# Dynamic convolution with a gated MLP: from tile 5 on, VectorE and SBUF transfers turn the tiles instead of TensorE

**Trace summary.** The page is one execution under the profiler, slowest core; times in us unless marked ns, Lnnn a source line. Parts: engine busy times, 40 slices in busy tenths (PEclk is TensorE's granted clock), DMA queues, the critical chain, the costliest instruction groups (busy, mean ns, idle before and its releaser), DMA issues.

```text
span 1376.5 us, 19798 instructions
## 1 busy us (share of the span) xinstructions
PE 1351.8 (98%) x7120; PEld 1178.8 (86%) x7120; DVE 1004.5 (73%) x1457; ACT 603.0 (44%) x982; POOL 0.7 (0%) x6
## 2 busy tenths in 40 slices
PE   5999999999999999999999999999999999999998
PEld 3888888888888888888888888888888888888887
DVE  8876767777777777767777677776777777687753
ACT  4444444444443444535345443444444445344443
POOL 0000000000000000000000000000000000000000
PEclk9999999999999999999999999999999999999999
DMA  7001102011020100102010020110201102010000
GB/s 224 14 35 48 40 0 75 11 47 40 0 75 11 58 28 31 44 11 75 11 43 32 11 75 11 47 40 0 75 11 47 40 5 70 11 68 12 12 0 24
DMA packets 16185, 52.25 MB, mean 38 GB/s; under 512 B 1840, under 2 KB 6956, under 8 KB 16168
## 3 DMA queue, kind: packets, MB, share of 16 engines
q1 hardware_dynamic: 16070, 51.72, 10.9%
q10 hardware_dynamic: 98, 0.30, 0.1%
HBM read 39.43 MB, written 12.58 MB: 38 GB/s over the span
## 4 chain that ended last, share of the span: by engine, by line
PE 97%; DVE 1%; ACT 1%; DMA 0%; issue 0%; ACTq 0%; DVEq 0%
PE up_ps L630 64%; PE y_ps L642 21%; PE y_ps L645 10%; PE turn_ps L607 1%; PE turn_ps L610 1%; DVE tap_x L199 0%; DVE acc L204 0%; DMA x_in<-in_x_dram 0%; DVE hid L466 0%; DVE a_lo L450 0%; ACT h_hi L330 0%; ACT w_hi L346 0%; ACT sig L325 0%; ACT y_parts L340 0%; PE y_ps L653 0%
## 5 line engine op out<-in xcount | busy, mean ns | idle before, releaser
L466 DVE TENSOR_TENSOR hid<-up_ps,sig 128x512 f32<-128x512 f32 x384 | 265.6, 692 | 287.4 <-PE up_ps L630 124.9
L642 PE MATMUL y_ps<-w_parts,h_hi 128*128 128x384 f32 x1536 | 461.4, 356 | 0.0
L330 ACT CAST h_hi<-hid 128x512 fp32r<-128x512 f32 x384 | 238.9, 622 | 445.0 <-DVE hid L466 445.0
L645 PE MATMUL y_ps<-w_parts,h_lo 128*128 128x192 f32 x1536 | 385.1, 251 | 0.0
L325 ACT ACTIVATE sig<-up_ps 128x512 f32<-128x512 f32 x384 | 230.1, 599 | 269.7 <-PE up_ps L630 269.5
L470 DVE TENSOR_TENSOR h_lo<-hid,h_hi 128x512 fp32r<-128x512 f32 x384 | 264.4, 689 | 70.5 <-ACT h_hi L330 67.8
L630 PE MATMUL up_ps<-a_hi,w_hi 128*128 128x512 f32 x768 | 310.1, 404 | 1.8 <-ACT sig L325 1.3
L645 PEld LDWEIGHTS y_ps<-w_parts,h_lo 128*128 128x128 f32 x1536 | 292.4, 190 | 13.9
L630 PE MATMUL up_ps<-a_rem,w_hi 128*128 128x512 f32 x768 | 303.6, 395 | 0.4 <-DVE a_rem L457 0.4
L630 PE MATMUL up_ps<-a_hi,w_lo 128*128 128x512 f32 x768 | 302.0, 393 | 0.0
L630 PE MATMUL up_ps<-a_lo,w_hi 128*128 128x512 f32 x768 | 301.6, 393 | 0.0
(11 more groups left out here) (38 smaller groups left out, 345.6 us busy)
## 6 DMA issues: line engine op xcount, KB each, us to landing
x_in<-in_x_dram SPq DMA_DIRECT2D x30, 960.0 KB
out_dram<-y SPq DMA_DIRECT2D x31, 384.0 KB, 2.4
gen<-in_weight_gen_dram SPq DMA_DIRECT2D x15, 224.0 KB, 2.5
w_raw<-in_moe_w_out_dram SPq DMA_DIRECT2D x1, 1152.0 KB, 6.4
w_raw<-in_moe_w_gate_dram SPq DMA_DIRECT2D x6, 128.0 KB, 6.4
w_raw<-in_moe_w_val_dram SPq DMA_DIRECT2D x6, 128.0 KB, 6.7
x_in<-in_x_dram SPq DMA_DIRECT2D x1, 768.0 KB
w_raw<-in_moe_w_gate_dram SPq DMA_DIRECT2D x2, 256.0 KB, 6.6
```

The lines of the kernel that those rows point to most:

```text
L330: act.copy(h_hi[k % HB][:], hid[k % 2][:]).then_inc(h_hi_done, 1)
L466: dve.tensor_tensor(hid[k % 2][:], val_ps(k)[:], sig[k % 2][:], ALU.mult).then_inc(hid_done, 1)
L642: pe.matmul(y_ps[:, b, 0:2 * D], h_hi[k % HB][:, cols], w2_parts[:, j].rearrange("p a d -> p (a d)"), start=(j == 0), stop=False, skip_gro ...
L645: mm = pe.matmul(y_ps[:, b, 0:D], h_lo[k % HB][:, cols], w2_parts[:, j, 0], start=False, stop=(j == FC - 1), skip_group_check=True)
```

**Old kernel.**

- median of 3 runs: 1378.84 us
- profiled execution, its own time: 1378.28 us
- its span: 1376.5 us
- TensorE (PE) busy: 1351.8 us, 98%
- VectorE (DVE) busy: 1004.5 us, 73%
- ScalarE (ACT) busy: 603.0 us, 44%
- granted TensorE clock, mean: 0.999
- chain that ended last: PE 97%, DVE 1%, ACT 1%
- DMA packets: 16185, 52.25 MB, 10.9% of 16 engines on SyncE's queue

**Task.**

```python
w = exp(weight_gen - max(weight_gen, axis=-1))
w = w / (sum(w, axis=-1) + 1e-9)                       # [B, S, 8, 7]
x_pad = concatenate([zeros(B, 6, D), x], axis=1)
attn = einsum('bshk,bskhg->bshg', w, windows_of_7(x_pad)).reshape(B * S, D)
gate = 1 / (1 + exp(-(attn @ w_gate)))                 # [16384, 1536]
out = (gate * (attn @ w_val)) @ w_out                  # [16384, 192]
```

**Change tried.** For tiles 5 to 31 TensorE's six transposes go. VectorE turns `attn_main` and `attn_rem` in 32x32 blocks within SBUF (`flip`); 16 and 8 transfers, issued by SyncE, move the blocks into `turned_main` and `turned_rem`; the splits read these instead of PSUM. The convolution of a tile begins at unit 8 of one tile and ends at unit 4 of the next, the flips are at unit 5, the splits stay at units 9 and 10. Loads and stores of SyncE are put in the order of this plan, and the exponential goes from unit 7 to unit 3. In pair 0 the softmax takes a whole pair at once, the exponential's table is loaded by a first instruction on one column (`spark`), the high parts of the up weights are made in six pieces, the first gate and value matmuls are interleaved (`first_up`), and the remainder is turned within the last unit of a tile, between gate and value.

```diff
     TURN = FC - 3
+    BY_DMA = 5
+    BLK = 32
+    MAIN_DMAS = (P // BLK) ** 2
+    REM_DMAS = (P // BLK) * (REM // BLK)
     TURN_FIRST = FC - 2
-    EXP_AT = 7
+    EXP_AT = 3
+    EXP_AT_SECOND = 7
...
         def turn_at(pair, half):
-            return TURN_FIRST if isinstance(pair, int) and pair == 0 else TURN + half
+            return (TURN_FIRST if isinstance(pair, int) and pair == 0 else TURN) + half
...
+            def shuffle(pair, i):
+                n = dma_tile(pair, i)
+                sp.wait_ge(a_lo_done, APARTS * (2 * pair + i))
+                sp.wait_ge(flip_done, 2 * n + 1)
+                for q in range(P // BLK):
+                    for c in range(P // BLK):
+                        sp.dma_start(turned_main[c * BLK:(c + 1) * BLK].rearrange("p (b q j) -> p b q j", b=TI, j=BLK)[:, :, q],
+                                     flip_main[q * BLK:(q + 1) * BLK].rearrange("p (b c j) -> p b c j", b=TI, j=BLK)[:, :, c])\
+                            .then_inc(main_landed, 16)
+                sp.wait_ge(flip_done, 2 * n + 2)
+                for q in range(P // BLK):
+                    for c in range(REM // BLK):
+                        sp.dma_start(turned_rem[c * BLK:(c + 1) * BLK].rearrange("p (b q j) -> p b q j", b=TI, j=BLK)[:, :, q],
+                                     flip_rem[q * BLK:(q + 1) * BLK].rearrange("p (b c j) -> p b c j", b=TI, j=BLK)[:, :, c])\
+                            .then_inc(rem_landed, 16)
+            def pair_steps(pair):
...
+                store(pair - 1, 1)
+                shuffle(pair, 1)
+                if there(1):
+                    load_x(pair, 1)
+                store(pair, 0)
+                if there(1):
+                    shuffle(pair + 1, 0)
+                if there(2):
+                    load_x(pair + 1, 0)
+                if there(3):
+                    load_gen(pair + 3)
...
             def a_parts_hi(pair, i, half):
+                if by_dma(pair, i):
+                    n = dma_tile(pair, i)
+                    if half == 0:
+                        act.wait_ge(main_landed, 16 * MAIN_DMAS * (n + 1))
+                        act.copy(a_hi[i][:], turned_main[:]).then_inc(a_hi_done, 1)
+                    else:
+                        act.wait_ge(rem_landed, 16 * REM_DMAS * (n + 1))
+                        act.copy(a_rem[i][0:REM], turned_rem[:]).then_inc(a_hi_done, APARTS - 1)
+                    return
...
+            def flip(pair, i, half):
+                n = dma_tile(pair, i)
+                dve.wait_ge(conv_step, CONV * (2 * pair + i + 1))
+                if half == 0:
+                    wait(dve, main_landed, 16 * MAIN_DMAS * n)
+                    dve.transpose(flip_main[:], attn_main[:].rearrange("p i d -> p (i d)")).then_inc(flip_done, 1)
+                else:
+                    wait(dve, rem_landed, 16 * REM_DMAS * n)
+                    dve.transpose(flip_rem[:], attn_rem[:].rearrange("p i d -> p (i d)")).then_inc(flip_done, 1)
+
             def a_parts_lo(pair, i, half):
+                if by_dma(pair, i):
+                    if half == 0:
+                        dve.wait_ge(a_hi_done, done + 1)
+                        dve.tensor_tensor(a_lo[i][:], turned_main[:], a_hi[i][:].bitcast(F32), ALU.subtract)\
+                            .then_inc(a_lo_done, 1)
+                    else:
+                        dve.wait_ge(a_hi_done, done + APARTS)
+                        dve.tensor_tensor(a_rem[i][REM:P], turned_rem[:], a_rem[i][0:REM].bitcast(F32),
+                                          ALU.subtract).then_inc(a_lo_done, APARTS - 1)
+                    return
...
+            STEADY_LATE, STEADY_EARLY = [0] * 8 + [1, 1, 1, 2], [2, 2, 2, 1, 2]
...
+            def fill_steady(pair, i, j):
...
+                if i == 0 or there(1):
+                    for n in placed(STEADY_EARLY, j, LATE):
+                        yield "conv next", n
+                if j == ADD_AT:
+                    yield "add", i
+                if j == 5 and (i == 0 or there(1)):
+                    yield "flip", 0
+                    yield "flip", 1
+                if i == 0 and there(1):
+                    for step in {5: (0,), 6: (1, 2), 7: (3,)}.get(j, ()):
+                        yield "softmax", step
+                if i == 1 and there(2):
+                    if j == 6:
+                        yield "maximum", pair + 2
+                    if j == 7:
+                        yield "less", pair + 2
+                if there(1):
+                    for n in placed(STEADY_LATE, j):
+                        yield "conv after", n
...
+            def first_up():
+                pe.wait_ge(a_hi_done, 1)
+                for g in range(2):
+                    up_half(0, 0, 0, g, range(2))
+                pe.wait_ge(a_lo_done, 1)
+                for g in range(2):
+                    up_half(0, 0, 0, g, range(2, 3))
+                pe.wait_ge(a_lo_done, APARTS)
+                for g in range(2):
+                    up_half(0, 0, 0, g, range(3, 5))
...
+                        up_half(2 * FC * pair + ahead, (ahead // FC) % 2, ahead, 0)
+                        if first and ahead == FC - 1:
+                            turn(0, 1, 1)
+                        if first and ahead == 2 * FC - 1:
+                            turn(1, 0, 1)
+                        up_half(2 * FC * pair + ahead, (ahead // FC) % 2, ahead, 1)
+                    for half in range(1 if first else 2):
+                        if ahead == turn_at(pair, half) and not by_dma(pair, 1):
                             turn(pair, 1, half)
+                        elif ahead == FC + turn_at(pair, half) and not by_dma(pair + 1, 0):
                             turn(pair + 1, 0, half)
```

More of the change, by code:

```diff
@@ L78, in dynamic_conv_glu_kernel @@
         w2_parts = sb("w2_parts", [P, FC, 2, D], F32R)
+        spark = sb("spark", [P, 1], F32)
         top = sb("top", [P, 2 * TI, H], F32)
@@ L87, in dynamic_conv_glu_kernel @@
         attn_rem = sb("attn_rem", [P, TI, REM], F32)
+        flip_main = sb("flip_main", [P, TI * P], F32)
+        flip_rem = sb("flip_rem", [P, TI * REM], F32)
+        turned_main = sb("turned_main", [P, N], F32)
+        turned_rem = sb("turned_rem", [REM, N], F32)
         tap_x = [sb(f"tap_x{i}", [P, TI, D], F32) for i in range(3)]
@@ L115, in dynamic_conv_glu_kernel @@
         x_loaded = [sem(f"x_loaded{i}") for i in range(2)]
-        gen_first = [sem(f"gen_first{i}") for i in range(2)]
         gen_loaded = sem("gen_loaded")
@@ L120, in dynamic_conv_glu_kernel @@
         halo_zero = sem("halo_zero")
+        spark_set = sem("spark_set")
         ident_set = sem("ident_set")
@@ L132, in dynamic_conv_glu_kernel @@
         turned = sem("turned")
+        flip_done = sem("flip_done")
+        main_landed = sem("main_landed")
+        rem_landed = sem("rem_landed")
         a_hi_done = sem("a_hi_done")
@@ L158, in turn_bank, with static, by_dma, dma_tile @@
             return up_ps[2] if isinstance(pair, int) and (pair, i, half) == (0, 0, 1) else turn_ps
-        def turn_at(pair, half):
-            return TURN_FIRST if isinstance(pair, int) and pair == 0 else TURN + half
[L165 to L172, removed]
+        def static(v):
+            return isinstance(v, int)
+        def by_dma(pair, i):
+            return not static(pair) or 2 * pair + i >= BY_DMA
+        def dma_tile(pair, i):
+            return 2 * pair + i - BY_DMA
+        def turn_at(pair, half):
+            return (TURN_FIRST if isinstance(pair, int) and pair == 0 else TURN) + half
+        def over_taps(v):
+            return v.unsqueeze(3).to_broadcast([P, 2 * TI, H, K])
         STEPS = [("x", 0, 0), ("x", 1, 0), ("x", 2, 0)]
@@ L236, in load_w1 @@
                                      w[P:D, cols]).then_inc(w1_loaded[c], 16)
[L238 to L241, removed]
             def load_gen(pair):
-                sp.wait_ge(less_top, pair + 1)
+                wait(sp, less_top, pair)
                 sp.dma_start(gen[:].rearrange("p s h k -> p (s h k)"),
                              g_rows[:, bass.ds(2 * TI * H * K * pair, 2 * TI * H * K)]).then_inc(gen_loaded, 16)
-            first_gen(0)
+            load_gen(0)
             first_x(0)
@@ new lines, in pair_steps, with there @@
+            def pair_steps(pair):
+                def there(ahead):
+                    return not static(pair) or pair + ahead < PAIRS
+                store(pair - 1, 1)
[9 more added lines that the diff above has]
+                    load_gen(pair + 3)
@@ L289, in _ @@
+            load_x(0, 0)
+            load_x(0, 1)
+            load_gen(2)
+            store(0, 0)
+            load_x(1, 0)
+            store(0, 1)
+            load_gen(3)
+            load_x(1, 1)
+            store(1, 0)
+            load_x(2, 0)
+            load_gen(4)
+            with nc.Fori(2, PAIRS - 3, engines=[sp.engine], hint_back_edge=True) as pair:
+                pair_steps(pair)
```

(182 more changed lines are left out.)

10 lines of the change are left out of this document (5 added, 5 removed).

**Outcome.** New time over old: 0.9877, so faster.

The changed kernel takes 1362.87 us (median of 4 runs, 1362.63 to 1362.98), against 1378.77 us for the kernel before on the same chip: a ratio of 0.9877, with a 95% interval of 0.9865 to 0.9889, or 15.9 us less. The profiled execution's span falls from 1376.5 to 1361.2 us. The forecast was 1358 us.

The account below looks back on a forecast made before the run. The prediction took TensorE, never resting from 120 to 1320 us, to bound the kernel. Transposes taken away (17.8 us) and pair 0 (3 us) gave 1378.8 - 17.8 - 3 = 1358 us, range 1354 to 1370.

Parts of the forecast that it names:

- The transposes, forecast at 17.8 us: Tiles 5 to 31: TensorE loses its transposes, 0.45 + 0.21 = 0.66 us a tile, 17.8 us over 27 tiles.
- it just fits: 24 SyncE transfers a tile: main part lands at 13.4 us, wanted about 15; remainder at about 18.2, wanted at 18.5.
- VectorE's room for the block turns: VectorE's two block turns take perhaps 1.1 us a tile, against about 11 us free in each tile.
- Pair 0, forecast at 3 us: From 60 to 120 us TensorE idles 3.6 us; turns moved inside other work and earlier table load give about 3 back.
- so only instructions taken from TensorE shorten this stretch: From 120 to 1320 us TensorE never rests, so only removing its instructions helps, as long as nothing new makes it wait.
- each unit left keeps its 3.44 us: A TensorE unit of ten up and eight down matmuls without a transpose takes 3.44 us; none should exceed it.
- The slower outcome that was named: 128-byte transfers at say 0.8 us each: remainder about 3 us past slack in 27 tiles, kernel near 1440 us; slower at 0.12.

**Why the prediction was right, and which terms were not.**

**The outcome.** The changed kernel takes 1362.87 us instead of 1378.77. It is faster because TensorE, which bounds the kernel, no longer makes the transposes of 27 tiles, and because pair 0 waits less. It is not 7.4 us faster still because the tensor `spark`, four bytes in each partition, moved the matmuls' operands by 32 bytes. With `spark` allocated last and no instruction changed, the same kernel takes 1355.5 us.

That the forecast of 1358 us came this near is in part luck: it had the transposes 1.9 us too large, pair 0 3.5 us too small, and left out the 7.4 us of the layout.

The account of the spans, read from the starts of the units of TensorE (before, changed with `spark` last, changed; a unit is ten up and eight down matmuls, and a tile has 12):

| stretch | before | `spark` last | changed |
|---|---|---|---|
| to unit 0 (the first after a down) | 31.57 | 29.67 | 29.34 |
| units 0 to 30 (pair 0, start of 1) | 109.99 | 105.42 | 106.20 |
| units 30 to 46 | 56.39 | 56.39 | 56.81 |
| units 46 to 380 (tiles 5 to 31 turned) | 1168.02 | 1152.11 | 1158.56 |
| after it | 10.51 | 10.20 | 10.26 |
| span | 1376.5 | 1353.8 | 1361.2 |

**The transposes, forecast at 17.8 us: right in kind, 1.9 us too large.** The forecast was 0.45 us for the main and 0.21 us for the remainder, in 27 tiles. With the operands at their old places the steady stretch gave 15.9 us. The differences are that the unit after the transposes had been 0.04 us shorter than others (3.41 us in the kernel before), so a tile gives 0.62 us and 27 give 16.7, and 0.8 us, mostly of late transfers. With TensorE turning all tiles again, and all else of the change kept (`spark` too), the time was 1382.23 us, 19.4 us more. There the transposes' own steps are 17.7 us; most of the rest is that one tile of each pair has units of 3.480 us instead of 3.467, as the old kernel has with everything from `top` on shifted. What makes them longer is open.

**The transfers hidden behind other work, "it just fits": right, by little.** The forecast had the main part land 13.4 us and the remainder 18.2 us after VectorE starts unit 5, with 0.6 us for an issue and 2.5 us for a landing. In a tile of the steady part, unit 5 starts at 624.81 us and the last transfer lands at about 642.9 us, 18.1 us later; ScalarE reads it at 643.39. Each issue took 0.64 us with its gap and each landing 1.8 us: the one was put too small, the other too large, and over 24 issues the two errors cancel. In 4 of the 27 tiles turned by transfers, the first and the last three, ScalarE waited for the remainder, 4.8 us in all, and TensorE for 0.3 of them. The worst was a tile in which the eight issues of the remainder took longer:

```profile
1218.89 7.70 SPq L304 DMA_DIRECT2D turned_rem<-flip_rem  x8
...
1227.89 0.62 ACT L371 CAST a_rem<-turned_rem 64x512 fp32r<-64x512 f32 x1 [2.00 <-DMA turned_rem<-flip_rem]
1228.61 0.69 DVE L531 TENSOR_TENSOR a_rem<-turned_rem,a_rem 64x512 fp32r<-64x512 f32 x1 [1.91 <-ACT a_rem L371]
1229.35 0.50 PE L761 MATMUL up_ps<-a_hi,w_hi 128*128 128x512 f32 x1 [0.32 <-DVE a_rem L531]
```

A wait of 2.0 us on ScalarE became 0.47 us in the unit and 0.09 in the next; the rest was slack. The small pieces themselves cost little, 12 ns for each added packet. By the Trainium skill's page "DMA: Bandwidth & Descriptors", section "Why small descriptors are slow (HBM only)", transfers between SBUF and SBUF escape the penalty of small descriptors. This trace does not show it in the packets' own time: the added ones moved 10.66 MB in about 1106 engine-microseconds, 9.6 KB in each, where the queue before moved 51.72 MB in about 2400, 21.5 KB in each. With the queue at 16.1% of 16 engines this cost the kernel nothing that the trace shows.

**VectorE's room for the block turns: right.** They took 0.70 and 0.44 us, 1.14 a tile where 1.1 was estimated, and TensorE waited for no convolution.

**Pair 0, forecast at 3 us: mis-sized.** It gave 6.5 us with the operands at their old places (1.9 up to unit 0, 4.6 in units 0 to 30). The forecast read only the idle time after 60 us. The remainder's transposes had waited for VectorE's `a_lo` twice, the first time from 58.8 us on, and the unit with both groups of transposes took 6.77 us:

```profile
61.11 0.41 PE L610 MATMUL turn_ps<-ident,attn_rem 128*128 128x128 f32 x2 [2.30 <-DVE a_lo L450]
...
105.77 0.41 PE L610 MATMUL turn_ps<-ident,attn_rem 128*128 128x128 f32 x2 [2.47 <-DVE a_lo L450]
```

With the remainder put between gate and value of the last unit, the two units took 3.92 and 4.05 us instead of 6.77 and 3.41: 2.2 us for each of two turns. The waits for the remainder's low part and the sigmoid around the first up matmuls, 0.4 and 1.3 us in the kernel before, went as well. These sizes are read from the traces; no run took the changes in pair 0 apart.

The two rests may have a second price, which the forecast did not have. In two traces of the old kernel with tensors shifted, the granted clock goes to its lower level (0.50, 1.2 GHz) within 2 us of the end of such a rest, at both rests in one trace and at the first in the other, and the two units there take about 1.5 us longer. In the traces of the unshifted kernel and of it with everything from `top` on shifted, with the same rests, the clock stays full there. But the unshifted kernel's 21 executions beside the experiments ran at a mean granted clock of 0.997 to 0.999, from 1378.4 us at the highest to 1382.7 at the lowest. The 18 executions of three kernels without these rests (the changed one, it with `spark` last, and it with TensorE turning all tiles) stayed at 0.999 to 1.000, each kernel within 1 us. That the rests let the clock fall is the likely reading; no run removed them alone.

**The missing term: "so only instructions taken from TensorE shorten this stretch" and each unit left keeps its 3.44 us.** Units took 3.467 us, and this is the step that failed. It cost 7.4 us of span: without it the changed kernel measured 1355.5 us. The chain of proof: with one unused column ahead of `top`, the kernel before goes from 1380.17 to 1391.63 us; with the six moving operands of the up matmuls (`a_hi`, `a_lo`, `a_rem`) shifted by 32 bytes and what lies behind them by 64 it takes 1391.21 (unshifted, in the same set of runs: 1379.58); with only what lies behind them shifted by 32 it takes 1375.87, which is 4.3 us less than before. The third is the surprise: the best of the layouts tried for the old kernel is neither its own nor the one that `spark` gives. The shift of 32 bytes is the shown cause. Which operand pays is only narrowed down: the eight down matmuls of a unit are 0.009 to 0.015 us slower whenever the tensors behind `a_rem` are moved, and the ten up matmuls are slower only where `a_hi`, `a_lo` and `a_rem` are moved. The old kernel loses more (11.5 us) from the same 32 bytes than the changed one (7.4); the traces show where: 3.1 of the 4.1 us lie between units 46 and 380, 1.8 in one tile of each pair, whose units take 3.480 us in place of 3.467, and 1.1 in the unit behind the remainder's transposes, 3.407 us before, which loses its shorter time. What makes these two, and why a start address changes the time of a matmul at all, stays open; no run told it. The Trainium skill's page "SBUF — State Buffer", section "Operand start alignment", says that an operand must start at a multiple of its element size, and calls this a matter of legality, not of speed. Every layout here keeps that rule, and those of the old kernel differ by 1.1% in time.

The slower outcome that was named, issues of 0.8 us that leave the remainder 3 us late in every tile, did not come: they took 0.64.

**What to carry to other kernels.**

Where one engine is busy all the time, read the length of its repeated unit to the nanosecond in both traces: here a difference that stood in every unit, with no wait beside it, was layout and not scheduling. Before blaming or praising a change, check what its new tensors do to the addresses of the old ones; a small tensor that is allocated last moves none of them. Work that the bounding engine can give away is worth its step in the timeline (0.62 us a tile here), not its busy time (six transposes of 272 ns are 1.6 us). A sum that comes near can hold errors that cancel, so compare a forecast with the trace stretch by stretch.

**What the runs showed of the hardware.**

- The time of fp32r matmuls depends on where tensors start in SBUF: units of 3.447 us with all at the old places, 3.467 to 3.480 with everything from `top` on 32 bytes off, 3.473 with the up matmuls' moving operands 32 bytes off and the tensors behind them 64, 3.433 with only the tensors behind them 32 bytes off.
- A transfer of 16 KB in pieces of 128 bytes within SBUF was issued in 0.60 us (median), once in 1.39 us, and landed in 1.8 us; an added packet took 12 ns of a DMA engine.
- VectorE's block turn of 128x512 fp32 took 0.705 us, of 128x256 0.44 us.
- With the granted clock at 0.50 from 110 to 113 us, after a rest of TensorE of 2.47 us, the steps of the up matmuls were 0.43 us instead of 0.23.
